# A bucket row of 208 numbers in place of 202, in a kernel of short attention and two mixtures of experts

### What does this kernel compute?

```python
# x [4, 3584, 192], weight [8, 7]; 14336 tokens, 8 experts, F = 1024, float32
w = softmax(weight)                                   # per head, over 7 taps
x = causal_depthwise_conv(x, w)                       # each head's 24 columns have their own taps
# first layer
do = x @ w_skip > 0
e = argmax(x @ w_gate); g = softmax(x @ w_gate)[e]
x[do] = x[do] + g * (relu(x[do] @ w1[e]) @ w2[e])
# second layer
logits = unit(x) @ unit(expert_emb).T / tau
e = argmax(logits); g = softmax(logits)[e]
out = g * (relu(x @ w1_[e]) @ w2_[e])
```

### Which lines change?

`ROW` is rounded up to a multiple of 16 numbers: 208, or 832 bytes. The six numbers behind the id are set to zero by GpSimd, in the row buffers of the routing stage. One of those buffers holds setup data first, so that a part of it is cleared in time for `NCONST`. What TensorE loads into a register now goes into a second one through a maximum.

```diff
-    ROW = D + E + 2
+    LINE = 64 // 4
+    ROW = -(-(D + E + 2) // LINE) * LINE
...
-        assert DIAG + H * K + H * 2 * P <= GT * ROW
+        SETUP = DIAG + H * K + H * 2 * P
+        assert SETUP <= GT * ROW
+
+        SETUP_ROWS = -(-(SETUP - (C_ID + 1)) // ROW)
...
-        NCONST = 25
+        NCONST = 26
...
# in both layers of TensorE's program
+            ready_read = pe.alloc_register("ready_read_0")
             def look_ahead(j):
-                pe.reg_load(ready_of, info[0:1, 0, bass.ds(j, 1)])
+                pe.reg_load(ready_read, info[0:1, 0, bass.ds(j, 1)])
+                pe.reg_alu(ready_of, ready_read, 1, ALU.max)
                 pe.reg_load(slot_of, info[0:1, 2, bass.ds(j, 1)])
...
-                    pe.reg_load(pairs_of[q - 1], n_half[0][0:1, q - 1:q])
+                    pe.reg_load(pairs_read, n_half[0][0:1, q - 1:q])
+                    pe.reg_alu(pairs_of[q - 1], pairs_read, 0, ALU.max)
...
# GpSimd
+            pool.memset(xrow[XR - 1][:, SETUP_ROWS:, C_ID + 1:ROW], 0.0).then_inc(c_const, 1)
             pool.memset(fill[:, :], 0.0).then_inc(c_late, 1)
...
-            pool.wait_ge(c_late, 1 + SUB)
+            for r in range(XR - 1):
+                pool.memset(xrow[r][:, :, C_ID + 1:ROW], 0.0).then_inc(c_late, 1)
+            pool.wait_ge(c_late, 1 + SUB + XR - 1)
```

More of the change, by code:

```diff
@@ L1196, in first_layer_pe @@
             pairs_of = [pe.alloc_register(f"pairs_of_0_{k}") for k in range(3)]
+            pairs_read = pe.alloc_register("pairs_read_0")
             def tables(q):
@@ L1290, in second_layer_pe @@
             pairs_of = [pe.alloc_register(f"pairs_of_{k}") for k in range(3)]
+            pairs_read = pe.alloc_register("pairs_read_1")
+            ready_read = pe.alloc_register("ready_read_1")
             def look_ahead(j):
-                pe.reg_load(ready_of, info[0:1, 0, bass.ds(j, 1)])
+                pe.reg_load(ready_read, info[0:1, 0, bass.ds(j, 1)])
+                pe.reg_alu(ready_of, ready_read, 1, ALU.max)
                 pe.reg_load(slot_of, info[0:1, 2, bass.ds(j, 1)])
@@ L1310, in second_layer_pe @@
                     if t + 1 == EARLY and q >= 1:
-                        pe.reg_load(pairs_of[q - 1], n_half[1][0:1, q - 1:q])
+                        pe.reg_load(pairs_read, n_half[1][0:1, q - 1:q])
+                        pe.reg_alu(pairs_of[q - 1], pairs_read, 0, ALU.max)
             skip = pe.snap(pairs_of[0], min_val=0, max_val=NPAIRS)
```

### What did one profiled run look like?

One profiled execution on the slowest core, in us unless ns is written; L12 is line 12 of the kernel. 1 busy time (PEld: TensorE's weight loads), 2 busy tenths in 40 slices (PEclk: granted clock), 3 DMA queues, 4 the chain that ended last, 5 costly groups with the idle time before them and its releaser, 6 DMA issues.

```text
span 1225.8 us, 28260 instructions
## 1 busy us (share of the span) xinstructions
PE 1130.0 (92%) x8172; PEld 1073.5 (88%) x8173; DVE 764.4 (62%) x2242; ACT 565.5 (46%) x1556; POOL 468.1 (38%) x592
## 2 busy tenths in 40 slices
PE   5987787688999999999987999999999999999996
PEld 3865566578999999999987999999999999999996
DVE  6543346557777877777757565665656556565553
ACT  3532223322443433433434565655556556565553
POOL 1165445541212212222123454444445445454443
PEclk9987676689999999999999999999999999999998
DMA  5443314261223223123222313131312214111111
GB/s 174 142 139 107 99 48 128 78 199 49 63 64 96 61 62 97 52 70 96 57 62 93 109 45 104 45 112 52 108 46 68 81 45 114 46 45 49 49 55 37
DMA packets 63798, 99.44 MB, mean 81 GB/s; under 512 B 10147, under 2 KB 49786, under 8 KB 63632
## 3 DMA queue, kind: packets, MB, share of 16 engines
q1 hardware_dynamic: 42000, 48.28, 13.7%
q0 software_dynamic: 21760, 50.69, 13.5%
HBM read 64.47 MB, written 34.97 MB: 81 GB/s over the span
## 4 chain that ended last, share of the span: by engine, by line
PE 72%; DVE 12%; issue 7%; another core or an unknown queue 3%; ACT 2%; DVEq 2%; DMA 1%; SPq 1%; POOL 0%; POOLq 0%; ACTq 0%
PE ph L1115 30%; PE py L1126 19%; PE py L1131 9%; PE ph L1715 3%; PE ph L1716 2%; DVE h_lo L872 2%; DVE xrow L1578 1%; PE pt L1104 1%; DVE w1s L440 1%; PE py L1745 1%; DVE y_sum L932 1%; PE py L1744 1%; DVE xT_b L1604 1%; PE py L1743 1%
## 5 line engine op out<-in xcount | busy, mean ns | idle before, releaser
L1126 PE MATMUL py<-w2s,h_hi 128*128 128x384 f32 x1472 | 446.5, 367 | 3.1 <-issue 3.0
L1115 PE MATMUL ph<-xa_hi,w1s 128*128 128x256 f32 x1472 | 388.3, 285 | 6.8 <-issue 6.5
L628 ACT ACTIVATE h_hi<-ph 128x512 fp32r<-128x512 f32 x368 | 217.8, 592 | 328.5 <-PE ph L1115 307.1
L1131 PE MATMUL py<-w2s,h_lo 128*128 128x192 f32 x1472 | 349.2, 257 | 7.3 <-DVE h_lo L872 5.3
L872 DVE SCALAR_TENSOR_TENSOR h_lo<-ph,h_hi 128x512 fp32r<-128x512 f32 x368 | 249.4, 689 | 139.1 <-ACT h_hi L628 119.5
L1115 PE MATMUL ph<-xb,w1s 128*128 128x256 f32 x1472 | 294.7, 281 | 0.0
L1131 PEld LDWEIGHTS py<-w2s,h_lo 128*128 128x128 f32 x1472 | 281.6, 193 | 8.2 <-issue 7.2
L1115 PEld LDWEIGHTS ph<-xa_hi,w1s 128*128 128x128 f32 x1472 | 279.4, 190 | 8.3 <-issue 8.2
L1126 PEld LDWEIGHTS py<-w2s,h_hi 128*128 128x128 f32 x1472 | 273.8, 191 | 6.2 <-issue 6.0
L1115 PEld LDWEIGHTS ph<-xb,w1s 128*128 128x128 f32 x1472 | 227.1, 190 | 0.0
L1115 PE MATMUL ph<-xa_lo,w1s 128*128 128x256 f32 x736 | 207.0, 281 | 0.0
(11 more groups left out here) (264 smaller groups left out, 1616.5 us busy)
## 6 DMA issues: line engine op xcount, KB each, us to landing
xg<-bucket_rows POOLq DMA_DIRECT2D x89, 202.0 KB, 2.7
w2raw<-in_moe_w SPq DMA_DIRECT2D x16, 768.0 KB
w1raw<-in_moe_w SPq DMA_DIRECT2D x16, 512.0 KB
w1raw<-in_moe_w SPq DMA_DIRECT2D x32, 256.0 KB
work<-in_x SPq DMA_DIRECT2D x4, 1440.0 KB
work<-in_x SPq DMA_DIRECT2D x4, 1344.0 KB
bucket_rows<-fill SPq DMA_DIRECT2D x24, 202.0 KB
xg_rest<-bucket_rows POOLq DMA_DIRECT2D x58, 64.0 KB, 2.6
```

The lines of the kernel that those rows point to most:

```text
L628: act.activation(h_hi[:, 2 * q:2 * q + 2, :], ph[q][:, :].rearrange("p (c t) -> p c t", c=2), ACT.Relu).then_inc(layers[l]["h_high"], 1)
L1115: ins = pe.matmul(to, w, v[:, :], start=n == 0, stop=n == len(parts) - 1)
L1126: return pe.matmul(py[s][:, 0:2 * D], h_hi[:, f, t], w2s[:, slot, f, :, :].rearrange("p c d -> p (c d)"), start=f == 0, stop=f == FC - 1)
L1131: return pe.matmul(py[s][:, 0:D], h_lo[:, f, t], w2s[:, slot, f, 0, :], start=False, stop=False)
```

### What were the times without the change?

| | |
|---|---|
| time, median of 3 runs | 1158.4 us (1156.2 to 1162.92) |
| the profiled execution's span | 1225.8 us |
| TensorE busy in it | 1130.0 us (92%) |
| VectorE, ScalarE, GpSimd busy | 764.4, 565.5, 468.1 us |
| mean granted TensorE clock | 0.949 |
| DMA: moved, mean rate | 99.44 MB, 81 GB/s |

### What happened to the run time?

The kernel needs nearly the same time, 0.3% more.

| | before | after |
|---|---|---|
| time, median of 20 runs | 1157.22 us (1154.6 to 1162.92) | 1160.76 us (1158.88 to 1164.02) |
| ratio to before | | 1.003 (95% interval 1.0019 to 1.0041) |
| span of the profiled execution | 1225.8 us | 1161.5 us |
| mean granted TensorE clock in it | 0.949 | 0.976 |

The change made the kernel 0.3% slower, 3.5 us.

What follows compares the result with a forecast made beforehand. The prediction took TensorE to bound the kernel. A possible 1.1 us saving between the layers and 0 to 1 us for register operations summed to 0 us, give or take one or two: 1157.5 us, range 1150 to 1165.

Steps and rivals of the forecast that it cites:

- TensorE bounds this kernel: Steady part of the second layer: TensorE busy for all of 200 us, DMA share 0.23, so DMA work delays nobody.
- What the change does: Bucket rows 3% longer and on a 64-byte line, memsets in the setup, a dependent register operation per TensorE tile.
- the sum: Whole kernel: all effects together 0 us, give or take one or two, before the noise of the routing stage.
- The new register operation: TensorE's program, about 87 tiles looking ahead in mid-product: queued matmuls cover it, cost 0 to 1 us.
- The rival named for a slower end: Queued matmuls leave a third of 0.29 us uncovered on 87 tiles: 8 us, 1166 us; slower by over 0.5%: 0.18.
- Aligned rows: Between the layers: a fifth off the last fill (2.61 us) and the gather behind it (2.67 us) would save 1.1 us.
- room in the routing stage: While tokens are routed, GpSimd is busy only 31.32 of 60 us and the DMA share is 0.34.

### Why was the prediction wrong?

The main cause: a bucket row is also the width of tiles in SBUF, and making those tiles larger moved the weights and the activations of the products against each other. Their distance went from 320 past a multiple of 512 bytes to a multiple of 512, and each matmul of a first product then took 119.9 ns and not 117.8 ns, a tile of the second layer 9.72 us on average and not 9.62 us. With rows of 202 and only the addresses of the changed kernel, the kernel took 1163.08 us, ratio 1.0058 (1.0038 to 1.0079); the same program with the old addresses took 1157.62 us, ratio 0.9999 (0.9985 to 1.0014). With rows of 208 and the products' tiles at their old addresses it took 1152.98 us, ratio 0.9977 (0.996 to 0.9995), against 1.003 as the change was made. From either side placement costs 0.5 to 0.6% by these ratios, 6 to 7 us. By the medians of the first pair it is 5.5 us, and in their profiles the 55 tile periods of the second layer alone took 534.8 us at the new addresses and 529.6 us at the old ones, 5.2 us more. It is the distance that counts: with 320 unused bytes ahead of the activations in the changed kernel, the weights where the change had put them, a first product took 4.71 us as before; with 224 bytes ahead of both, and so the changed distance, it took 4.80 us.

Point by point:

- TensorE bounds this kernel, and what the DMA engines do in the steady part ends in nobody's wait. Right. TensorE is busy for all of 900 to 1100 us in both kernels. It was read as a proof that nothing of the change could reach it there; but the same 200 us held 1560 matmuls before and 1546 after.
- What the change does was listed as longer rows, a 64-byte line in DRAM, memsets and a register operation. This is the step that failed: the list left out that `ROW` sizes `fill`, `xrow`, `xg` and `yrow`, and with them sets the address of every tile allocated behind them. The term "placement of the products' tiles" was not in the sum at all; it measured 5 to 7 us.
- The new register operation was to cost 0 to 1 us. Right. With it and rows of 202 at the old addresses the ratio was 0.9999, and a tile took 9.62 us. The rival named for a slower end, a third of 0.29 us showing on each of 87 tiles (8 us), came near the 0.1 us that a tile of the second layer did lose, but for a reason that was not there; a time near its 1166 us would have been luck.
- Aligned rows were to save 1.1 us if they took a fifth off the last fill and the gather between the layers. No fifth is seen to come off: the two took 3.80 and 2.79 us in the changed kernel's profile and 2.61 and 2.67 us before, and over all the kernels the fill scatters from 2.25 to 4.03 us. The whole times leave room for a saving elsewhere. With the slow product the ratio is 1.0058 with rows of 202, and 1.003 and 1.0051 in two kernels with rows of 208 (the changed one, and the one with 32 bytes ahead of `w1s`); with the fast product it is 0.9999 and 0.9977. That gives 0.1 to 0.3% to the rows, 1 to 3 us, and none of the three differences is clear of the intervals of its two ratios. The last pair also differs in where `xg_rest`, `starts` and the tiles of the routing stage lie. Where something is saved is not settled. The DMA issues of the page show a candidate; in the kernel with rows of 202 at the new addresses:

```profile
bucket_rows<-yrow,idx_out POOLq DMA_INDIRECT x66, 2.9
```

And in the changed kernel:

```profile
bucket_rows<-yrow,idx_out POOLq DMA_INDIRECT x66, 2.4
```

The median scatter of the first layer's results lands in 2.4 us in all five kernels with rows of 208, and in 2.8 and 2.9 us in the two with rows of 202 whose profiles give it. Whether that shortens the end of a layer was not shown, since what a single profile shows between the layers varies by 3 us or more from kernel to kernel.
- GpSimd was to have room in the routing stage, at 31.32 of 60 us. This did not hold in general. In the changed kernel GpSimd was busy for 45.68 us of 60 to 120 us, at a clock of 1.00, with its scatters on the chain (4% of it in the page's shares), and with rows of 202 the same stretch has 45.67 us. It changed nothing in the result, since a scatter takes GpSimd 1004 to 1014 ns with either row.
- The sum was 0 us, give or take one or two. Measured were 3.5 us more: 5 to 7 us lost to placement, less what the rows gave back, 1 to 3 us as far as the times show it. A result within half a per cent of before did not mean that nothing had happened.

Not settled is why the distance matters. A first product reads only `w1s` and the activations `xa_hi`, `xa_lo` and `xb`, which lie 1,024 bytes apart, but each gap moved the tiles behind it too, those that other engines write meanwhile among them. Two remainders by 512 were run: 0 (slow, in four kernels, with weights at 0, 0, 32 and 224 past a multiple of 512) and 320 (fast, in four, with weights at 224 three times and at 0 once). Whether 512 is the true period, or 128 or 256, no run shows. That the load of the next weights and the stream of activations get in each other's way when they run through SBUF in step would fit, and is only argued. The Trainium skill, in "TensorE: Matmul & The Clock Gate", section "Step-by-step: what each phase is for", says that TensorE has two independent read ports to SBUF, so that loading the next weights takes no bandwidth from the running matmul. Steps of 117.8 and 119.9 ns by the distance between the two operands are not what a full independence would lead one to expect; that the two reads meet is not shown by any run.

### What carries over to other kernels?

A size that is shared by a DRAM layout and by tiles on the chip moves every tile allocated behind it; before judging such a change, put the new size into the allocations and see which operands moved against each other, and when timing it, hold the old addresses with gaps. An engine that is busy for a whole stretch can still be slower in it, so compare the number of its instructions in equal stretches, or the distance between the starts of tiles, and not its busy share. A small net change can be two larger ones: undo one part at a time before calling it nothing, as here the wanted gain, 0.2% with an interval from 0.05 to 0.4%, came out only with the addresses put back.

### What did the runs show of the hardware?

- The step between float32 matmuls of 128x256 with a new weight load each was 117.8 ns at a granted clock of 1.00 where weights and activations lay 64,832 bytes apart in SBUF, and 119.9 ns where it was 65,024 bytes, with the weights and the activations at several places. 320 unused bytes ahead of the activations (65,344 bytes) brought the faster step back.
- A start on a 64-byte line of SBUF neither helped nor hurt: with the distance kept, 0 and 32 bytes past such a line both gave 4.80 us for a first product.
- The second product reacted too, by the parity of the tile: the rest of a tile's period, from the start of the last matmul of the first product to the next tile, was 5.03 us for even and odd tiles before and 5.08 and 5.01 us in turn after. With `w1s` 224 bytes later it was 5.01 us for both while the first product stayed slow. What sets this was not looked into.
